# Load order at the start, a first chunk with waits per group, and a bank of its own for the last product

## The edit

The loads of k and p for group 1 are issued ahead of v for group 0, and piece 3 of w_in ahead of piece 3 of w_out. The first chunk (n == 0) waits for the low parts of each group just ahead of that group's three matmuls, where it waited for both groups ahead of the first. In the last unit (LAST) product 4 is accumulated in the banks that product 2 used, started afresh; product 7 now ends the other bank's sum. ScalarE copies that sum to SBUF once VectorE has added it to its other block, and VectorE adds product 4 from its bank to that copy, ahead of the store.

```diff
--- before.py
+++ after.py
@@ -242,6 +242,7 @@
         gs_sum_ready, gs_hi_ready, gs_lo_ready = sem("gs_sum_ready"), sem("gs_hi_ready"), sem("gs_lo_ready")
         g_used, y_done, y_drained = sem("g_used"), sem("y_done"), sem("y_drained")
         y1_stored, y2_stored, y2_drained = sem("y1_stored"), sem("y2_stored"), sem("y2_drained")
+        last_copied = sem("last_copied")
 
         def wait_down(engine, n):
 
@@ -289,6 +290,8 @@
             return t[:, :].rearrange("p (a c) -> p a c", a=2)
 
 
+        LAST = NQ * UG - 1
+
         def is_up(u):
             return u % UG < UP
 
@@ -301,7 +304,7 @@
 
         def m_ps(u, product, a):
 
-            if product == 2:
+            if product == 2 or u == LAST and product == 4:
                 bank = h2_ps[a]
             elif product == 5 or product == 3:
                 bank = y_ps[a]
@@ -498,8 +501,8 @@
                                  ).then_inc(x_in, 16)
 
             load_kp(0, 0)
+            load_kp(0, 1)
             load_v(0, 0)
-            load_kp(0, 1)
             load_q(0, 0)
             load_v(0, 1)
             load_q(0, 1)
@@ -509,8 +512,8 @@
             load_w_in(0, 2)
             load_w1_out(1)
             load_w1_out(2)
+            load_w_in(0, 3)
             load_w1_out(3)
-            load_w_in(0, 3)
             load_kp(1, 0)
             load_w1_out(4)
             load_v(1, 0)
@@ -800,15 +803,11 @@
 
             def up1(T, c):
                 n, b = T * FC + c, batch_of(T)
-                if n == 0:
-                    pe.wait_ge(pw_lo_first, NR)
-                elif n == 1:
+                if n == 1:
                     pe.wait_ge(pw_lo_ready, NR)
                 elif T != 1 and c % NF == 0:
                     pe.wait_ge(pw_lo_ready, NR * (b * NF + c // NF + 1))
-                if T < 2 and c == 0:
-                    pe.wait_ge(a2_lo_ready, NR * (T + 1))
-                elif c == 0:
+                if n > 0 and c == 0:
                     pe.wait_ge(a2_lo_ready, NR * (b + 2))
                 if T >= 2:
                     pe.wait_ge(mish_ready, n)
@@ -820,6 +819,10 @@
                 halves_of = [(c % 2, T * HT, HT)] if T < 2 else [(0, 0, HT), (1, HT, HT)]
                 for bank, first, width1 in halves_of:
                     for r in range(NR):
+                        if n == 0:
+
+                            pe.wait_ge(pw_lo_first, r + 1)
+                            pe.wait_ge(a2_lo_ready, r + 1)
                         w_hi, w_lo = (w[f // 2][:, f % 2 * NR + r, cols] for w in (up_hi, up_lo))
                         x_hi, x_lo = (x[b % 2][:, r, first:first + width1] for x in (a2_hi, a2_lo))
                         h = h1_ps[bank][:, 0:width1]
@@ -880,10 +883,12 @@
                         pe.wait_ge(m_copied, 6 * u + COPIED[5] + a)
                     elif product == 7:
                         pe.wait_ge(m_copied, 6 * u + COPIED[6] + a)
+                    elif u == LAST:
+                        pe.wait_ge(m_added, 6 * u + ADDED[2] + a)
                     else:
                         pe.wait_ge(m_added, 6 * u + ADDED[7] + a)
-                n, first = width(q), product in (1, 2, 5) and k == 0
-                end = product in (2, 3, 4) and k == parts_of(u) - 1
+                n, first = width(q), (product in (1, 2, 5) or u == LAST and product == 4) and k == 0
+                end = (product in (2, 3, 4) or u == LAST and product == 7) and k == parts_of(u) - 1
                 for kc in range(KH):
                     w_hi, w_lo = w_ring[:, m % NSLOT, 0, kc, :], w_ring[:, m % NSLOT, 1, kc, :]
                     if is_up(u):
@@ -1043,6 +1048,12 @@
                 for a in range(2):
                     wait_product(act, u, 4, a)
                     nc.scalar.copy(c_block(u, 2, 1, a), m_ps(u, 4, a)).then_inc(y2_drained, 1)
+
+            def copy_last(u):
+
+                for a in range(2):
+                    act.wait_ge(m_added, 6 * u + ADDED[7] + a)
+                    nc.scalar.copy(c_block(u, 2, 1, a), m_ps(u, 7, a)).then_inc(last_copied, 1)
 
             def tanh_h(u, e):
                 for a in range(2):
@@ -1193,7 +1204,7 @@
                 for s in range(UP):
                     up_unit(q, s)
                 down_unit(q)
-            drain_21(NQ * UG - 1)
+            copy_last(LAST)
 
 
         @block.vector
@@ -1334,6 +1345,13 @@
                     dve.wait_ge(m_copied, 6 * u + COPIED[{2: 1, 3: 6, 7: 5}[product]] + a)
                     block = c_block(u, i, j, a)
                     nc.vector.tensor_tensor(block, block, m_ps(u, product, a), ALU.add).then_inc(m_added, 1)
+
+            def add_last(u):
+                for a in range(2):
+                    wait_product(dve, u, 4, a)
+                    dve.wait_ge(last_copied, a + 1)
+                    block = c_block(u, 2, 1, a)
+                    nc.vector.tensor_tensor(block, block, m_ps(u, 4, a), ALU.add).then_inc(y2_drained, 1)
 
             def minus_tanh(u, e):
                 for a in range(2):
@@ -1568,6 +1586,7 @@
                 for s in range(UP):
                     up_unit(q, s)
                 down_unit(q)
+            add_last(LAST)
 
 
 _INS = ["q", "k", "v", "p", "moe_w_in", "moe_w_out", "moe2_w_in", "moe2_w_out"]
```

## What the kernel has to compute

```python
def sm_attn(qq, kk, vv):                      # softmax attention, scale 1/sqrt(64)
    s = scale * np.matmul(qq, kk.transpose(0, 1, 3, 2))
    s = s - np.max(s, axis=-1, keepdims=True)
    a = np.exp(s)
    a = a / (np.sum(a, axis=-1, keepdims=True) + 1e-09)
    return np.matmul(a, vv)
# q, k, v: (8, 8, 576, 64); p: (8, 8, 32, 64)
p_packed = sm_attn(p, k, v)
out = sm_attn(q, p_packed, p_packed)
x = out.transpose(0, 2, 1, 3).reshape(4608, 512)
# first layer, w_in (512, 2048), w_out (2048, 512)
h = x @ w_in
sp = np.where(h > 20.0, h, np.log1p(np.exp(np.minimum(h, 20.0))))
x = (h * np.tanh(sp)) @ w_out
# second layer, weights of its own, the same shapes
h = x @ w_in2
y = (h - np.tanh(h)) @ w_out2
```

## The kernel as it stood

| | before |
|---|---|
| time, median of 3 runs | 1403.65 us (1403.23 to 1405.74) |
| time of the profiled execution | 1404.6 us |
| its span in the profile | 1402.8 us |
| TensorE matmul busy | 1382.3 us (99%) |
| VectorE busy | 770.9 us (55%) |
| ScalarE busy | 704.4 us (50%) |
| GpSimd busy | 148.7 us (11%) |
| mean DMA rate | 212 GB/s |
| TensorE's share of the chain that ended last | 96% |

### One profiled run, no edit

The page is one execution under the profiler, slowest core; times in us unless marked ns, Lnnn a source line. Parts: engine busy times, 40 slices in busy tenths (PEclk is TensorE's granted clock), DMA queues, the critical chain, the costliest instruction groups (busy, mean ns, idle before and its releaser), DMA issues.

```text
span 1402.8 us, 22806 instructions
## 1 busy us (share of the span) xinstructions
PE 1382.3 (99%) x8516; PEld 1153.0 (82%) x8516; DVE 770.9 (55%) x1093; ACT 704.4 (50%) x1252; POOL 148.7 (11%) x182
## 2 busy tenths in 40 slices
PE   5999999999999999999999999999999999999998
PEld 3888878787787878788988888888888888888898
DVE  5653343535343342524446696568766795668566
ACT  4655555565646465544444445544544454444453
POOL 0001222212122212223500000000000000000000
PEclk9999999999999999999999999999999999999999
DMA  6844666566666664455656777777776877677899
GB/s 245 286 159 127 202 208 191 191 182 210 188 192 206 200 202 114 157 167 164 234 177 195 252 207 239 195 225 236 224 209 194 268 207 224 194 225 208 286 355 324
DMA packets 206126, 296.97 MB, mean 212 GB/s; under 512 B 58304, under 2 KB 79040, under 8 KB 206016
## 3 DMA queue, kind: packets, MB, share of 16 engines
q1 hardware_dynamic: 206016, 295.50, 67.0%
HBM read 239.99 MB, written 55.44 MB: 211 GB/s over the span
## 4 chain that ended last, share of the span: by engine, by line
PE 96%; DMA 2%; DVE 1%; ACT 1%; issue 0%; SPq 0%; ACTq 0%; DVEq 0%
PE y_ps L844 9%; PE y_ps L845 9%; PE y_ps L843 9%; PE y_ps L893 9%; PE y_ps L895 9%; PE y_ps L894 9%; PE h_ps L893 7%; PE h_ps L894 7%; PE h_ps L895 7%; PE h_both L826 6%; PE h_both L828 5%; PE h_both L827 5%; PE at_ps L736 2%; DMA w_ring<-w_products 1%; PE at_ps L694 1%; PE at_ps L716 1%
## 5 line engine op out<-in xcount | busy, mean ns | idle before, releaser
L844 PE MATMUL y_ps<-g_lo,w_out_hi 128*128 128x512 f32 (+2 forms) x640 | 236.5, 370 | 0.0
L843 PE MATMUL y_ps<-g_hi,w_out_hi 128*128 128x512 f32 (+2 forms) x640 | 236.3, 369 | 0.0
L845 PE MATMUL y_ps<-g_hi,w_out_lo 128*128 128x512 f32 (+2 forms) x640 | 235.9, 369 | 0.0
L1326 DVE TENSOR_TENSOR g_lo<-g_all,g_hi 128x512 fp32r<-128x512 f32 (+1 forms) x144 | 92.3, 641 | 261.3 <-ACT g_hi L1022 261.0
L1007 ACT ACTIVATE g_all<-h_both 128x512 f32<-128x512 f32 x112 | 67.1, 599 | 211.1 <-PE h_both L828 211.0
L826 PE MATMUL h_both<-a_hi,up_hi 128*128 128x288 f32 x512 | 158.6, 310 | 5.2 <-DVE a_lo L1287 5.2
L828 PE MATMUL h_both<-a_hi,up_lo 128*128 128x288 f32 x512 | 151.6, 296 | 0.0
L827 PE MATMUL h_both<-a_lo,up_hi 128*128 128x288 f32 x512 | 151.4, 296 | 0.0
L826 PEld LDWEIGHTS h_both<-a_hi,up_hi 128*128 128x128 f32 x512 | 96.7, 189 | 48.8 <-issue 39.8
L845 PEld LDWEIGHTS y_ps<-g_hi,w_out_lo 128*128 128x128 f32 x640 | 120.1, 188 | 19.0
L843 PEld LDWEIGHTS y_ps<-g_hi,w_out_hi 128*128 128x128 f32 x640 | 120.2, 188 | 15.4
(11 more groups left out here) (139 smaller groups left out, 2693.5 us busy)
## 6 DMA issues: line engine op xcount, KB each, us to landing
w_ring<-w_products SPq DMA_DIRECT2D x560, 256.0 KB, 3.0
w_in_raw<-in_moe_w_in SPq DMA_DIRECT2D x30, 1024.0 KB, 5.4
w_products<-w_new SPq DMA_DIRECT2D x112, 256.0 KB, 2.3
v_nat<-in_v SPq DMA_DIRECT2D x16, 640.0 KB, 5.2
kT<-in_k SPq DMA_DIRECT2D x16, 576.0 KB, 4.3
qT<-in_q SPq DMA_DIRECT2D x16, 576.0 KB, 4.5
w_raw<-in_moe_w_out SPq DMA_DIRECT2D x16, 512.0 KB, 4.8
x_raw<-x_layer SPq DMA_DIRECT2D x16, 512.0 KB, 5.9
```

What stands on the lines that cost most here:

```text
L843: nc.tensor.matmul(y_ps[j][:, 0:width1], w_out_hi[:, c, js], gh, start=c == 0, stop=False)
L844: nc.tensor.matmul(y_ps[j][:, 0:width1], w_out_hi[:, c, js], gl, start=False, stop=False)
L845: last = nc.tensor.matmul(y_ps[j][:, 0:width1], w_out_lo[:, c, js], gh, start=False, stop=c == FC - 1)
L1326: nc.vector.tensor_tensor(g_lo1[:, n % 3, 0:width1], g_source(n), g_hi1[:, n % 3, 0:width1].bitcast(F32), ALU.subtract).then_inc(g_lo_read ...
```

## Timing with the edit

The edit hardly moved the run time (-0.16%).

| | before | changed |
|---|---|---|
| median | 1403.73 us (15 runs, 1402.88 to 1406.40) | 1401.39 us (15 runs, 1399.02 to 1403.50) |
| ratio | | 0.9984, 95% interval 0.9978 to 0.9991 |
| span of the profiled execution | 1402.8 us | 1397.2 us |
| TensorE matmul busy | 1382.3 us | 1379.0 us |

The kernel became 2.3 us faster by the medians, and 0.16% by the ratio. The two profiled executions differ by 5.6 us, more than twice the difference of the medians, so a good part of what they show between them does not belong to the edit.

The account below looks back on a forecast made before the run. TensorE, busy 1382.3 of 1402.8 us, was taken as the bound, with time only in its gaps. Gains of 0.9 + 0.5 + 0.7 + 0.6 = 2.7 us gave 1400.9 us, range 1399.8 to 1402.3.

Parts of the forecast that it names:

- The w_in piece: Idle of 0.72 us at 40.35 for piece 3 of w_in, queued behind a w_out load; issued earlier, gains 0.7 us.
- The feared contention with the w_out piece: Risk that the earlier w_in piece delays a w_out piece that ScalarE takes in order; gain could be 1.5 us less.
- k and p of group 1: At the start, group 1's scores idle 0.92 us for p; with k and p ahead of v, 0.9 us gained.
- The first chunk: Near the start, its three group-0 matmuls run before group 1's low part arrives; 0.5 of their 0.7 us gained.
- The end: In the last unit, product 4 waited 0.48 us for product 7's add; in its own bank, 0.6 us gained.
- tail even: Final copy of 0.37 us becomes an add, two of which took 0.74 us, so the tail costs nothing extra.
- The clock: Chunk cut by a pause, so clock may rise some 7 us later, losing 3.5 us, ending 1404.4; chance of slower 0.04.

## Review

### Why the prediction came out near, and where it was wrong

The forecast was 2.7 us less, 1400.9 us, from four waits removed, with no net cost. The measured median is 1401.39 us, 2.3 us less (ratio 0.9984, interval 0.9978 to 0.9991, or 0.9 to 3.1 us). The main cause is the load orders. With both reorders alone, on the kernel before, the time fell from 1403.94 to 1401.71 us, ratio 0.9984 (0.9975 to 0.9994), as much as with the whole change. How the gain divides between the terms rests on the traces: the kernel before, measured once more without an edit, came out 0.9 us above itself (ratio 1.0006, 0.9998 to 1.0015), so a median does not show a term of less than about 1 us.

**The w_in piece (forecast 0.7 us): right.** The step was that piece 3 of w_in, queued behind a w_out load that waits for VectorE, would come in time if issued earlier. The issue of that load moved 5.8 us earlier, of which some 1.2 us are the earlier start of all that stands ahead of it. The kernel before, then the changed one:

```profile
34.11 0.47 SPq L414 DMA_DIRECT2D w_in_odd<-in_moe_w_in  x1
```

```profile
28.31 0.37 SPq L417 DMA_DIRECT2D w_in_odd<-in_moe_w_in  x1
```

With the old order TensorE idled 0.59 to 0.87 us for the piece in all four executions, with the new order in none of six. The reorder alone shortened the way from the end of group 1's low part of the attention weights a2 to piece 3 from 14.77 to 13.97 us, which is 0.8 us; in both the clock rose 5.8 us behind that end. Where it rose 4.9 and 5.0 us behind it (the new end alone, and both reorders alone) the two ways were 14.51 and 13.61 us, 0.9 us apart. By the time the reorder alone measured 0.9991 (0.9982 to 1.0000), 0.4 us by the medians, which does not resolve it. The feared contention with the w_out piece did not appear as a wait.

**k and p of group 1 (forecast 0.9 us): right mechanism, too large.** The 0.92 us of idle time stood in the one trace at hand and was taken as a constant. With the old order group 1's scores started at 10.48, 10.20, 9.56 and 10.35 us in four executions, with the new one between 9.41 and 9.55 in six. The means, 10.15 and 9.48, make 0.7 us, and one execution of the old kernel had no such wait. What was won there was kept up to the first chunk: a start at 9.44 us in place of 10.35 put the end of the low part of a2 at 24.93 in place of 25.85, with a clock that first rose late in both (20.8 and 21.4 us). Alone this reorder measured 0.9998 (0.9989 to 1.0007), which resolves nothing of that size.

**The first chunk (forecast 0.5 us gained): wrong, in sign.** The step took it as given that group 0's three matmuls would run as soon as their own low parts were there. (It also put them at 0.7 us, and they took 0.86, from 25.73 to 26.59; the transpose behind them set the 0.5 either way.) But the edit also deleted the branch `if n == 0`, and `elif T != 1 and c % NF == 0`, which before never saw chunk 0, now takes it: it waits for `pw_lo_ready` at 2, the full low part of both groups, which VectorE makes after all that the chunk needs. In both executions of the changed kernel the chunk started 0.98 to 0.99 us after the low part of a2, where with the old waits it was 0.14 to 0.15. The waits by group stand inside the loop and never act. Keeping chunk 0 out of that branch let it start 0.73 us ahead of that point, and piece 1 came 1.47 us behind it instead of 2.73 (1.86 with the old waits), so the intended split is worth 0.4 us there and the slip 0.9. The line was in the diff; I read the new wait and not the branch that chunk 0 now fell into.

At the next stage less than 0.9 us of the slip is left. At nearly the same end of the low part (23.44 and 23.49 us), piece 3 started at 37.18 with the old waits and at 37.52 with the new: 0.3 us. Another such pair (24.57 and 24.63) had 38.18 and 38.80: 0.6 us. The clock accounts for it: up to 28 to 30 us the matmuls ran at the lower of the two levels, 1.2 GHz (one of them took 0.44 us, and they followed each other every 0.24 us), and behind that at 2.4 GHz (0.29 us, every 0.13 us). A wait that falls before the clock rises pushes matmuls behind the rise, where they are short, and so gives about half of itself back. Half of 0.9 lies between the two pairs, and the rise itself makes up the rest: with the new waits it came at 28.4 against 28.7 us in the first pair, and at 29.8 against 29.5 in the second. By the medians the slip cannot be seen: 1401.47 us with the branch mended, 1401.34 with the old waits, 1401.39 and 1401.44 with the new.

**The end (forecast 0.6 us, tail even): right by the trace.** The step was that product 4 of the last unit, in a bank of its own, need not wait for the add of product 7. That wait (0.48 us and a slow restart) is gone in every kernel with the own bank. From the start of product 7 to the start of product 4 it is 5.75 to 5.86 us in five executions with the new bank, and 6.40 to 6.50 in four with the old one (a fifth, 6.92, also waited for weights), and the final add made the tail 0.04 us longer. From the start of product 7 to the end of the kernel it was 14.30 us in the changed kernel and 14.97 in the kernel before. Alone it measured 0.9998 (0.9987 to 1.0008), so the 0.6 us rest on the traces.

**The sum.** By the traces it is 0.8 for w_in, 0.7 for k and p on average, 0.6 for the end, less 0.3 to 0.6 for the slip: 1.5 to 1.8 us. That is inside the measured interval and below the 2.3 us of the medians. The rest stays open, and the traces show one place where it may lie. From the start of group 1's scores to the end of group 1's low part of a2 it took 15.10 to 15.50 us in the four executions with the old order, and 13.94 to 15.49 in the six with the new: two of the six had a clock that rose at 11.3 or 11.7 us, and none of the other eight before 15.9. On average that is 0.45 us. Whether the new order makes so early a rise likelier, or two such executions fell there by chance, is not shown; one execution of the kernel before had no wait for k and p and still the latest rise of all. So the step that failed is the first chunk, +0.5 us in the forecast and -0.3 to -0.6 us by the traces, and k and p were 0.2 us too large. That the forecast of 2.7 us lay within 0.5 us of the medians is in part luck, since it is 0.9 to 1.2 us above what its own four steps come to in the traces.

**The clock (named as the way to lose 3.5 us).** It did not turn the result: the rise behind the chunk came at 28.4 and 29.8 us in the changed kernel and at 31.4 and 30.7 in the kernel before, so not later. But it moved single executions. The stretch from group 1's scores to the end of group 1's low part of a2 took 13.94 us in the changed kernel's first execution and 15.10 in its second, with the same instructions. In the first the matmuls ran at the higher clock from about 11.3 us, in the second from about 16.2. In the second execution of the kernel before they stayed slow until 30.7 us (16 matmuls of the first packed weights took 1.99 us instead of 1.09). The Trainium skill, on the page "TensorE: Matmul & The Clock Gate" (section "What's actually happening"), says that the point at which the clock rises differs between runs of the same kernel, as the monitor does not start with the kernel. The traces agree that it differs, with rises at 11.3 and 16.2 us in one kernel; the reason is the page's, and no run here shows it.

**Why the two traces were 5.6 us apart.** Of that 0.9 us is the wait for k and p, 1.2 the clock before the first chunk, -0.8 the slip, 1.6 the wait for piece 3 together with the clock behind the chunk, 2.1 the w_ring weights in the second layer (waits of 1.8 us against 0.2, and a slow restart behind each), and 0.65 the end. The clock's 1.2 and the 2.1 did not repeat: a second pair of executions had spans of 1400.8 and 1399.6 us, 1.2 apart, with the clock's rise and the waits for weights at other values.

### What to carry to other kernels

When a diff removes the first branch of an if/elif chain, follow the case it served through the branches that remain before pricing what was put in its place; the releaser that the trace names for the first instruction (here the full low part, not the short one) shows such a slip at once. A load that a waiting load holds back in an in-order queue is worth moving where its wait shows in every execution; a wait of some tenths of a us behind first loads should be read from several executions before it is counted in full. When the terms are below a few us, compare stage by stage from a common event, since the spans of two profiled executions differed here by 5.6 us where the medians differed by 2.3.

### What the hardware showed that was not expected

- The same instructions, at the start of the same kernel, took 13.94 or 15.10 us, by where the clock rose; over all executions that stretch ran from 13.9 to 15.5 us.
- In the kernel before, the granted clock stands as 1.00 in the stretch from 9.4 to 17.4 us, although the 16 score matmuls there took 1.21 us, and the same ones 0.71 us at 46.31 us. There the durations tell the clock, and that column does not. In this execution the column agrees with them from 24.4 us on. In the second execution of the kernel before it stands at 1.00 in every stretch from 9.4 to 40 us, although the matmuls of the first chunk took 0.44 us there too, and those behind 31 us 0.29. The busy time by stretch of the kernel before (stretch, length, busy us and instructions of PE, PEld, DVE, ACT, POOL, then granted clock, DMA share, GB/s), and the later scores:

```profile
9.40:17.40 8.00, 6.60 (x119) 3.65 (x118) 2.76 (x9) 2.31 (x6) 0.00 (x0) 1.00 1.04 400
...
24.40:28.20 3.80, 2.47 (x14) 1.69 (x22) 3.68 (x9) 3.29 (x5) 0.00 (x0) 0.52 0.51 196
```

```profile
46.31 0.71 PE L672 MATMUL at_ps<-kT,pT 64*32 64x288 f32 x16
```

- Waits for w_ring weights in the second layer added up to between 0.2 us and 1.8 us in ten executions, with no relation to what was edited. What makes them late was not looked into.
